# Reordering the handover from attention to the first expert layer: last routing, weight loads, the transposes of tile 1 and the table reads

### What is the reference?

```python
def _attn_ref(u, v, z):
    scores = (1.0 / S) * np.matmul(z, z.transpose(0, 2, 1))        # S = 2496, 4 batches, d_qk 64
    return u * np.matmul(np.maximum(scores, 0.0) ** 2, v)          # d_model 256

def _moe_ref(x, w_skip, w_gate, w1, w2):                           # 9984 rows, 8 experts, F = 1024
    do_compute = x @ w_skip > 0
    out = x.copy()
    xc = x[do_compute]
    logits = xc @ w_gate
    e_idx = np.argmax(logits, axis=1)
    gate_w = softmax(logits)[e_idx]
    for e in range(E):
        mask = e_idx == e
        y[mask] = gate_w[mask, None] * (np.maximum(xc[mask] @ w1[e], 0.0) @ w2[e])
    out[do_compute] = xc + y
    return out

def _moe2_ref(x, modality_id, w_gate, modality_bias, w1, w2):      # all rows, no skip
    logits = x @ w_gate + modality_bias[modality_id]
    ...                                                            # the same sum over experts

def reference(...):
    x = _attn_ref(u, v, z).reshape(B * S, D)
    return _moe2_ref(_moe_ref(x, ...), ...)
```

### What does the change do?

In the routing of the last chunk, TensorE transposes the second half of the rows ahead of the prefix sums, and ScalarE copies it earlier. GpSimd issues the second half of `w2t` of turn 1 earlier, and `w2t` of turn 2 only when tile 1 has landed. SyncE issues the padding of turn 0 before it reads the tables, and loads the second copy of a tile's rows only after the tile has been transposed. TensorE transposes tile 1 after slice 6 of tile 0, both halves one after the other and in two PSUM banks, reads the tables of turns 0 and 1 in slices 5 and 6, and those of each later turn between the full tiles and the short tile of the turn before. In a short tile the prefix sums come after slice 2, not 3. VectorE adds the base before it waits for the exponentials.

```diff
--- before.py
+++ after.py
@@ -446,6 +446,7 @@
                             sp.dma_start(xin, rows).then_inc(q.x_loaded, 16)
                             if keep:
                                 par = sp.snap(t % 2, min_val=0, max_val=1)
+                                sp.wait_ge(q.x_transposed, t + 2)
                                 sp.wait_ge(q.y_out, t)
                                 sp.dma_start(tile_rows(par), rows).then_inc(q.x_kept, 16)
                             return
@@ -484,14 +485,17 @@
                         else:
                             sp.dma_start(xs[ds(at, rows), :], pad_row[0:rows, :]).then_inc(padded, 16)
 
+                    if ph == 0:
+                        pad(0, rows_in)
                     total = sp.value_load(cum[0:1, ph, E:E + 1], min_val=0, max_val=64)
                     lo = 1
                     for at in range(E):
                         hi = end_of(sp, ph, at)
-                        with sp.If(lo < hi):
-                            pad(at, rows_in)
-                        with sp.Else():
-                            pad(at, 1)
+                        if ph or at:
+                            with sp.If(lo < hi):
+                                pad(at, rows_in)
+                            with sp.Else():
+                                pad(at, 1)
                         def rows_complete():
 
                             sp.wait_ge(pv_done, NBUF + KT * CHUNKS)
@@ -573,9 +577,9 @@
                 pool.dma_start(stage1, w1[ds(e, 1), :, :].rearrange("o (k p) f -> p (o k) f", p=P)).then_inc(w1_loaded, 16)
                 pool.dma_start(stage2, w2[ds(e, 1), :, :].rearrange("o (f p) d -> p (o f) d", p=P)).then_inc(w2_loaded, 16)
 
-            def load_w2t(e):
-
-                for kd in range(KD):
+            def load_w2t(e, halves_=range(KD)):
+
+                for kd in halves_:
                     pool.dma_start(w2t_raw[e % 2][kd], w2t[e, kd * P:(kd + 1) * P, :]).then_inc(w2t_loaded[e % 2], 16)
 
             def split_low(turn_, slot):
@@ -651,9 +655,11 @@
             row_meta(CHUNKS)
             scatter_chunk(CHUNKS)
             wait(pv_done, NBUF + KT * CHUNKS)
+            load_w2t(1, (1,))
             wait(PH[1].x_transposed, 2)
-            load_w2t(1)
+            load_w2t(1, (0,))
             wait(gcols_made, 1)
+            wait(PH[0].x_loaded, 32)
             load_w2t(2)
 
             def scatter_out(t):
@@ -865,10 +871,10 @@
             xrow_half(CHUNKS, 0)
             copy_gcols(0)
             exp_chunk(CHUNKS)
+            xrow_half(CHUNKS, 1)
             lead_high(2)
             gpart_split_high(0)
             lead_high(3)
-            xrow_half(CHUNKS, 1)
             lead_high(4)
             lead_high(5)
             take_lead2(0)
@@ -880,7 +886,7 @@
                 q = PH[ph]
 
                 take_x(1, 0, pT)
-                take_x(1, 1, pT)
+                take_x(1, 1, pO[:, 2 * QW:3 * QW])
                 copy_gcols(1)
                 act.wait_ge(cum_ready, ph + 1)
                 total = act.value_load(cum[0:1, ph, E:E + 1], min_val=0, max_val=64)
@@ -1472,16 +1478,17 @@
                         dve.wait_ge(q.step, n[0])
 
                     T = SUB
+                    dve.wait_ge(q.prefix, idx)
+                    step(v_.tensor_tensor(rank[:, 0:T, 0:E], ranks[:, 0:T, :], base[:, None, E:GR].to_broadcast([P, T, E]), ALU.add))
+                    v_.tensor_tensor(base[:, E:GR], ranks[:, T, :], base[:, E:GR], ALU.add).then_inc(q.base, 1)
                     dve.wait_ge(q.exp, idx)
                     step(v_.tensor_reduce(den[:, 0:T, 1], ex[:, 0:T, 1, :], AX.X, ALU.add))
+                    step(v_.tensor_tensor(rank[:, 0:T, 0:E], rank[:, 0:T, 0:E], oh[:, 0:T, E:GR], ALU.mult))
                     step(v_.tensor_scalar(den[:, 0:T, 1], den[:, 0:T, 1], 1e-9, None, ALU.add))
                     dve.wait_ge(q.staged, idx + 1)
                     v_.reciprocal(x2s[:, :, GATE], den[:, 0:T, 1]).then_inc(q.step, 1)
                     n[0] = n[0] + 1
-                    dve.wait_ge(q.prefix, idx)
-                    step(v_.tensor_tensor(rank[:, 0:T, 0:E], ranks[:, 0:T, :], base[:, None, E:GR].to_broadcast([P, T, E]), ALU.add))
-                    step(v_.tensor_tensor(rank[:, 0:T, 0:E], rank[:, 0:T, 0:E], oh[:, 0:T, E:GR], ALU.mult))
-                    v_.tensor_tensor(base[:, E:GR], ranks[:, T, :], base[:, E:GR], ALU.add).then_inc(q.base, 1)
+                    dve.wait_ge(q.step, n[0])
                     step(v_.tensor_reduce(dest_f[:, 0:T], rank[:, 0:T, 0:E], AX.X, ALU.add))
                     v_.tensor_tensor(dest[:, 0:T], dest_f[:, 0:T], take[:, 0:T, 1], ALU.add).then_inc(q.dest, 1)
 
@@ -1493,7 +1500,7 @@
                         v_.tensor_tensor(wl, raw, wh.bitcast(F32), ALU.subtract).then_inc(wl_ready, 1)
 
                 xt_low(1, 0, pT)
-                xt_low(1, 1, pT)
+                xt_low(1, 1, pO[:, 2 * QW:3 * QW])
                 dve.wait_ge(q.h_used, 2 * NF)
                 dve.wait_ge(q.staged, 1)
                 tile_sums(lambda s: xlead[:, s, :])
@@ -1841,15 +1848,17 @@
                     last = t_.transpose(gate_banks(e)[1][:, q * P:(q + 1) * P], gcols[:, q * P:(q + 1) * P], ident[:, :])
                 last.then_inc(gpart_turned, 1)
 
-            def transpose_in(t, kd):
+            def transpose_in(t, kd, bank=None):
 
                 q = PH[0]
                 if kd == 0:
                     pe.wait_ge(q.x_loaded, 16 * t + 16)
                     pe.wait_ge(q.base, t)
-                pe.wait_ge(q.xt_split, 2 * t + kd)
+                if bank is None:
+                    bank = pT
+                    pe.wait_ge(q.xt_split, 2 * t + kd)
                 for s in range(SUB):
-                    last = t_.transpose(pT[:, s * P:(s + 1) * P], xin[:, s, kd * P:(kd + 1) * P], ident[:, :])
+                    last = t_.transpose(bank[:, s * P:(s + 1) * P], xin[:, s, kd * P:(kd + 1) * P], ident[:, :])
                 last.then_inc(q.x_transposed if kd else q.x_half, 1)
 
             pe.sem_inc(PH[0].h_used, NF)
@@ -1862,9 +1871,9 @@
             gate_columns(0)
             pe.wait_ge(o_summed, 2 * CHUNKS + 2)
             layer1(0, 2, TT)
+            route_rows(CHUNKS)
             prefixes(CHUNKS)
             gate_parts(0)
-            route_rows(CHUNKS)
             layer1(0, 3, TT)
             for f in range(QT, NF):
                 pe.wait_ge(PH[0].h_split, 4 + f - 3)
@@ -1873,16 +1882,22 @@
                     pe.wait_ge(xrow_copied, 2 * CHUNKS + 2)
                     turn_lead2(0)
             pe.wait_ge(gpart_low, 1)
+            def tile_ends(at):
+
+                return end_of(pe, 0, at), pe.value_load(full_to[0:1, 0, at:at + 1], min_val=0, max_val=64)
+
             for f in range(NF):
+                if f == 5:
+                    pe.wait_ge(cum_ready, 1)
+                    first_ends = tile_ends(0)
                 if f == 6:
+                    second_ends = tile_ends(1)
+                if f == 7:
                     pe.wait_ge(PH[1].xt_split, 2)
+                    pe.wait_ge(PH[0].xt_split, 2)
                     transpose_in(1, 0)
-                if f == 7:
-                    pe.wait_ge(cum_ready, 1)
-                    first_end = end_of(pe, 0, 0)
-                    first_full = pe.value_load(full_to[0:1, 0, 0:1], min_val=0, max_val=64)
+                    transpose_in(1, 1, pO[:, 2 * QW:3 * QW])
                     gate_columns(1)
-                    transpose_in(1, 1)
                 pe.wait_ge(PH[0].h_split, 4 + f + 1)
                 layer2(0, f, SUB, (lambda: pe.wait_ge(base_ready, CHUNKS + 1)) if f == 0 else None)
                 if f == 1:
@@ -1900,10 +1915,9 @@
                                          start=False, stop=(i == SUB - 1), skip_group_check=True)
                     last.then_inc(q.prefix, 1)
 
-                lo = 1
+                lo, ends = 1, first_ends
                 for at in range(E):
-                    hi = end_of(pe, ph, at) if at else first_end
-                    full = pe.value_load(full_to[0:1, 0, at:at + 1], min_val=0, max_val=64) if at else first_full
+                    hi, full = ends
                     h = at % 2
                     if at > 0:
                         gate_parts(at)
@@ -1939,6 +1953,8 @@
                                     transpose_in(t + 1, 0)
                                 if f == 5:
                                     transpose_in(t + 1, 1)
+                    if at + 1 < E:
+                        ends = tile_ends(at + 1) if at else second_ends
                     with pe.If(full < hi):
                         pe.wait_ge(wl_ready, WP * (at + 1))
                         pe.sem_inc(pe_passed, 1)
@@ -1947,7 +1963,7 @@
                             product1(full, f, SHORT * P)
                         for f in range(NF):
                             product2(full, f, SHORT)
-                            if f == 3:
```

(1 more changed line is left out.)

### What does the profiler show before the change?

How to read it: one execution, slowest core, us unless ns; L and a number is a source line. 1 busy time by engine, 2 the same in 40 slices (tenths; PEclk the granted TensorE clock), 3 DMA queues, 4 the chain that set the end, 5 groups by cost and what they waited for, 6 DMA issues and landing times.

```text
span 1451.5 us, 33323 instructions
## 1 busy us (share of the span) xinstructions
PE 1423.4 (98%) x11385; PEld 1242.6 (86%) x11385; DVE 970.1 (67%) x2425; ACT 775.7 (53%) x1556; POOL 264.6 (18%) x301
## 2 busy tenths in 40 slices
PE   9999999999999999999799999999999999999996
PEld 7888888889888898888789999998888888888886
DVE  8888888889888888888576677675333333333333
ACT  7677767677767677766254444444333333333332
POOL 1011111111111111111322222226112121211212
PEclk9999999999999999999899999999999999999999
DMA  5311030211321112032455556344111121111111
GB/s 124 103 53 46 30 103 29 68 31 44 103 66 36 36 52 70 31 112 59 162 164 161 171 171 200 116 161 130 53 44 55 35 73 44 44 45 44 56 35 40
DMA packets 77960, 116.04 MB, mean 80 GB/s; under 512 B 19035, under 2 KB 57443, under 8 KB 77820
## 3 DMA queue, kind: packets, MB, share of 16 engines
q1 hardware_dynamic: 59148, 55.14, 13.6%
q0 software_dynamic: 18672, 59.09, 11.9%
HBM read 82.19 MB, written 33.82 MB: 80 GB/s over the span
## 4 chain that ended last, share of the span: by engine, by line
PE 96%; issue 1%; DVE 1%; ACT 0%; POOL 0%; POOLq 0%; ACTq 0%; DVEq 0%
PE pO L1660 35%; PE pS L1981 11%; PE pO L1989 10%; PE pS L1649 10%; PE pO L1798 8%; PE pS L1809 6%; PE pO L1991 5%; PE pM L1981 4%; PE pM L1809 2%; PE pT L1969 1%; PE pO L1669 1%; PE pT L1852 1%; PE pM L1727 1%; PE pT L1712 1%; PE pO L1831 1%
## 5 line engine op out<-in xcount | busy, mean ns | idle before, releaser
L774 ACT ACTIVATE R<-pS 128x512 f32<-128x512 f32 (+1 forms) x400 | 213.5, 588 | 168.0 <-PE pS L1649 168.0
L1660 PE MATMUL pO<-AH,VH 64*128 64x512 f32 (+1 forms) x1520 | 297.5, 383 | 0.0
L1660 PE MATMUL pO<-AL,VH 64*128 64x512 f32 (+1 forms) x1520 | 297.1, 382 | 0.0
L1660 PE MATMUL pO<-AH,VL 64*128 64x512 f32 (+1 forms) x1520 | 297.1, 382 | 0.0
L1228 DVE TENSOR_TENSOR AL<-A,AH 128x512 fp32r<-128x512 f32 (+1 forms) x400 | 272.2, 680 | 13.7
L783 ACT ACTIVATE A<-R 128x512 f32<-128x512 f32 (+1 forms) x400 | 227.3, 626 | 0.0
L1989 PE MATMUL pO<-VL,AH 128*128 128x512 f32 x632 | 226.8, 398 | 0.0
L1226 DVE CAST AH<-A 128x512 fp32r<-128x512 f32 (+1 forms) x400 | 168.6, 421 | 39.4 <-ACT A L783 39.3
L610 POOL DMA_INDIRECT token_rows<-xrow,dest x80 | 84.7, 1058 | 519.3 <-issue 514.3
L1991 PE MATMUL pO<-VL,AL 128*128 128x256 f32 x632 | 177.3, 281 | 0.0
L1660 PEld LDWEIGHTS pO<-AH,VH 64*128 64x128 f32 x1520 | 146.9, 184 | 24.3 <-issue 0.2
(11 more groups left out here) (290 smaller groups left out, 2373.1 us busy)
## 6 DMA issues: line engine op xcount, KB each, us to landing
raw<-in_w_dram POOLq DMA_DIRECT2D x22, 1024.0 KB, 7.4
A<-token_rows SPq DMA_DIRECT2D x20, 536.0 KB, 3.8
uT<-in_u_dram SPq DMA_DIRECT2D x16, 512.0 KB, 3.7
AH<-token_rows SPq DMA_DIRECT2D x16, 402.0 KB, 4.0
xrow<-token_rows SPq DMA_DIRECT2D x15, 402.0 KB, 7.5
A<-in_w2t_dram POOLq DMA_DIRECT2D x8, 512.0 KB, 5.9
token_rows<-pad_row SPq DMA_DIRECT2D x8, 402.0 KB
raw<-in_z_dram SPq DMA_DIRECT2D x24, 128.0 KB, 3.7
```

Source lines behind the costliest of these rows:

```text
L774: s_.activation(R[k % 2][:, 0:n], pS[k % 2][:, 0:n], ACT.Relu, scale=1.0 / S).then_inc(relu_done, 1)
L1660: last = t_.matmul(pO[:, (KD * r + d) * QW:(KD * r + d) * QW + n], vv[rows, vo + k * D + d * P:vo + k * D + (d + 1) * P], a[k % NBUF][rows ...
```

### How fast was the old version?

| what | value |
|---|---|
| median of 3 runs | 1453.75 us (1453.3 to 1454.01) |
| the profiled execution | 1453.03 us, span 1451.5 us |
| PE busy | 1423.4 us, 98% of the span |
| DVE, ACT, POOL busy | 67%, 53%, 18% |
| PE idle before L1852 (`transpose_in`), releaser "issue" | 17.6 us in 9 places |
| PE idle before L1798 (`layer1`), 700 to 1000 us, "issue" | 2.2 us in 4 places, longest 1.1 |
| PE idle before L1841 (`gate_parts`), 700 to 1000 us, "issue" | 1.7 us in 5 places |
| load of `xin` (AH<-token_rows), 402 KB | 16 times, median 4.0 us from issue to landing |
| load of `w2t` | 8 pairs of 512 KB, median 5.9 us from issue to landing |

### Did it help?

Slower: a run takes 1.1% more time than it did.

The changed kernel takes 1468.85 us (median of 4 runs, 1467.52 to 1472.66) against 1453.53 us for the kernel before: ratio 1.0109, 95% interval 1.0088 to 1.013. It is slower by 15.3 us. The profiled execution took 1467.52 us, its span is 1466.0 us.

What follows compares the result with a forecast made beforehand. TensorE, busy 98% of the span, was taken to bound the kernel. Tile 1 starting 7.6 us earlier and about 0.5 us over later turns gave 1453.75 - 8.1 = 1445.7 us; predicted 1446.0 us, between 1442.8 and 1449.5.

Steps and rivals of the forecast that it cites:

- the room that the chain was given: Over a short tile: copy to padding 2.2 us, padding 4.8, load 7.3 make 14.3 us, about the 14.3 us between two loads.
- The forecast of the other side: Copy waits for transposes, next padding and load queue behind it: seven turns each 1.7 us late, 1457.5 us; slower had 0.04.
- the whole gain of 8.1 us: Whole kernel: the sum taken off 1453.75 us, from tile 1's earlier start and about 0.5 us over the later turns.
- tile 1 starts 7.6 us earlier: Handover from tile 0: load issued about 714.0, landed 718.2, then 3.2 us of work and 1.1 us of branch; start about 722.8.
- The branch, put at 1.1 us: TensorE's branch into the loop at the start of tile 1, after 3.2 us of work: 1.1 us.
- Short enough that the clock should mostly hold: TensorE's wait for tile 1's rows: a hole of about 2.2 us instead of 7.44, so the clock should mostly hold.
- That the copy slowed this load: Load of tile 1: 7.3 us against a median of 4.0, since turn 2's 1 MB of weights and the second copy shared the queues.
- Later table reads, the earlier base and the rest of the small moves: Seven later turns: table reads and earlier base give about 0.5 us; the rest is off TensorE's path.

### Why was the prediction wrong?

The prediction was 1446.0 us, 7.8 us faster, with a 4% chance of slower; measured were 15.3 us slower. It named the mechanism that made the kernel slower, and put nothing for it into its sum.

**The main cause: the new wait in SyncE's queue.** The change lets SyncE issue the second copy of a tile's rows only when the tile has been transposed. SyncE works in order, so the next turn's padding and the load that waits for the padding start later too, and TensorE stands at six of the seven boundaries between turns, 13.7 us in all. With that line alone taken out the kernel took 1452.1 us instead of 1468.85; with it alone added to the kernel before, 1469.92 instead of 1453.5. It costs 16 to 17 us either way. From the second transposes of tile 2 to those of the last tile it is 255.7 us with the line and 238.0 without. The waits are 13.7 us of these 17.8; a granted clock of 0.97 and 0.93 in the windows from 800 and from 850 us, 1.00 without the line, covers some of the rest. Against them stand 2.6 us by which tile 2 is ahead with the line.

**The step that failed was the room that the chain was given.** The prediction added up copy to padding 2.2 us, padding 4.8 and load 7.3 to 14.3 us, set that against 14.3 us between two loads over a short tile, and treated the tie as a small risk. The sum held: at three of the four boundaries over a short tile the way from the copy to the next transposes took 14.6, 14.3 and 14.4 us; at the fourth it was 15.8 (padding 5.3, load 7.9). The room did not hold. The chain begins behind the last transposes of one tile and must end ahead of the *first* transposes of the next, not of the next load, which is issued only behind that tile's last ones. In the kernel before these stand 12.5 us apart, which could have been read there:

```profile
799.47 0.49 PE L1852 MATMUL pT<-ident,AH 128*128 128x128 f32 x3
811.98 0.54 PE L1852 MATMUL pT<-ident,AH 128*128 128x128 f32 x3 [0.20 <-DVE base L1484]
```

The same boundary in the changed kernel:

```profile
798.43 0.49 PE L1861 MATMUL pT<-ident,AH 128*128 128x128 f32 x3
799.14 0.39 SPq L451 DMA_DIRECT2D xrow<-token_rows  x1
801.36 0.59 SPq L483 DMA_DIRECT2D token_rows<-pad_row  x1
805.52 0.40 SPq L446 DMA_DIRECT2D AH<-token_rows  x1
813.73 0.90 PE L1861 MATMUL pT<-ident,AH 128*128 128x128 f32 x3 [2.94 <-DMA AH<-token_rows]
```

From transposes to transposes it is now 15.3 us; without the line these are 12.2 us, and the difference is about the wait of 2.94 us. The four waits over short tiles are 12.4 us of the 13.7; over a full tile, with 14.3 us of room, they were 0.82 and 0.47 us. The forecast of the other side, seven waits of 1.7 us, gave no working for the 1.7; there were six with a mean of 2.3 us. It also kept the whole gain of 8.1 us in its 1457.5 us.

That the load takes 7 to 8 us at all, where it took 3.3 us at such a boundary without the line, comes with its later place. Without the line it went out 2.8 us ahead of the 2 MB of the next weights; now it goes out 3 to 5 us behind the first of them, and in 7 us of such a load 1.44 MB of the other queue, where GpSimd's transfers run, passed beside its 0.41 MB. No run moves the weights alone, so their share is inferred. With the padding issued a turn ahead, but the copy's wait kept, the kernel took 1463.4 us: three waits went, and three stayed.

**The term "tile 1 starts 7.6 us earlier" was too large, too.** Its parts, 718.2 + 3.2 + 1.1, make 722.5 and not the 722.8 that it states. Less 1.3 us, by which this profiled execution began its attention later than the one before, the load was issued at 714.6 (forecast 714.0, for the padding took 5.5 us and not 4.8) and the transposes began at 718.1 (forecast 718.2): two small errors cancelled. The work behind them took 3.15 us (forecast 3.2). The branch, put at 1.1 us, took 3.8, so that tile 1 started at 725.0, 5.3 us earlier. The 1.1 us were read where the DMA engines had been all but idle for 5 us until the hole began. Once the w2t loads of turn 2 (1 MB) run behind tile 1's load, they and the padding fill the queues just as TensorE branches into tile 1. Then the clock falls to half for the first products (granted clock 0.50 from 725 to 731 us), which no term had. "Short enough that the clock should mostly hold" was said of the hole ahead of the transposes, 1.97 us: there it was 1.00 until 724 us. That was partly luck, for in the run with the padding a turn ahead it was 0.50 from 719 to 722 us behind a hole of 1.86 us.

Two runs show what the w2t loads do. Moved behind the load in the kernel before, and nothing else, they widened the hole from 1.12 to 3.71 us and left the time where it was (1452.55 us). The change without the copy's wait, and with the w2t loads held until tile 1 runs, had a hole of 1.09 us and took 1448.7 us, 3.4 us less than with them in the way. Traffic isn't all that sets the hole: with the copy's wait alone added to the kernel before, the queues were as quiet as before and the hole was 2.04 us, and the work ahead of it, at full clock instead of half, was done earlier and hid less. Of the 2.6 us by which the first of the two runs widened the hole, about 0.6 are of this kind.

**The second copy and the load of tile 1.** That the copy slowed this load, as the prediction said, is mostly not borne out: with the copy moved away alone, TensorE waited 7.5 us for the load as before, and with the w2t loads moved away alone, 4.1 us. With those out of the way the copy cost the load about 1 us (4.4 us from issue to transposes with it beside the load, 3.5 us without). Without the copy's wait tile 1 started at 728.70 us, though, and with it at 726.34: in the run without it the clock fell to half behind the longer hole, and the work took 4.7 us instead of 3.15. So taking the line out gives back a part of what the change had won there, and the rest of the change is worth 1.4 us, not 8.

**What held.** Later table reads, the earlier base and the rest of the small moves were put at 0.5 us over the later turns. Without the copy's wait the traces give 1.1 us between tile 2 (transposes at 743.82 us against 743.31 before) and the last tile (981.80 against 982.40). The waits for the base are gone; against that stand one wait of 1.1 us for the one-hot rows, ahead of the prefix sums of a short tile (0.2 us with the w2t loads held), and a hole of 2.2 us at one turn's start that was 0.59 us before. These weren't tried one by one.

### What carries over to other kernels?

A wait put into an in-order queue delays all that stands behind it; here one such line cost 16 to 17 us. Follow the queue to the next transfer that somebody needs and compare its landing with the *first* use, not with the next issue. When such a sum comes out even, it is no small risk; here the true room was 2 us short of it. It is worse if the delay puts the transfer behind a larger one. Transfers that are moved "behind" something run at a new place, and a jump of an engine into code not run before is a place to keep free of them.

### What did the runs show of the hardware?

A jump of TensorE into the tile loop leaves a hole whose length depends on other data in the queues and on the work ahead of it: 1.1 us where the DMA share is near zero as the packet below starts and the work ahead ran mostly at half clock, 2.0 us with the share as low and that work at full clock, 3.7 to 4.0 us with a share of 0.97 to 1.07. The part of the clock is inferred from two traces, for no run changes it alone. In each of the seven traces an instruction packet precedes the first product by about 3 us (2.9 to 3.3; before: packet between 727.3 and 727.6, product at 730.38; after: between 723.2 and 723.5, and 726.34). The profile page's count of 80 packets in 1.31 MB on that queue makes 16.4 KB each. The Trainium skill, page "Runtime: NRT & Kernel Launch", section "Instruction fetch mechanics", says that a taken branch to a target outside the window held by the sequencer forces a fetch by DMA before it can go on, and gives blocks of 16 KiB; the packets agree with that. That data in the queues delay the packet is what the two runs that differ only in the place of the 1 MB show (packet 2.5 us behind the first transposes of tile 1 with it held, 5.4 us without); that the packet is TensorE's own is inferred from its place in the hole, not read.

The same 402 KB load landed 3.3 us after its issue with little beside it, 4.1 us beside the second copy, 7.2 us beside the copy and the 1 MB of w2t loads, and 7.9 us behind 2 MB of weights.
